# Laying the expert shares out by neighbouring tokens, keeping block sums in PSUM, and working on both banks of a PSUM pair at once

### What is the reference?

```python
def _moe_ref(x, w_in, w_out):                       # x is 1152 x 512, w_in 512 x 2048
    h = np.maximum(x @ w_in, 0.0)
    return (h * h @ w_out).astype(np.float32)

def _moe2_ref(x, domain_probs, w1, w2):             # 4 experts, w1[e] 512 x 1024
    N, D = x.shape
    E = w1.shape[0]
    p = domain_probs / (domain_probs.sum(-1, keepdims=True) + 1e-09)
    out = np.zeros((N, D), dtype=np.float32)
    for e in range(E):
        h = np.maximum(x @ w1[e], 0.0)
        out += p[:, e:e + 1] * (h @ w2[e])
    return out.astype(np.float32)

def reference(**kwargs):
    attn_out = _attn_ref(**attn_kwargs)             # q, k, v: 2 x 8 x 576 x 64
    B, H, S, D = attn_out.shape
    x = np.ascontiguousarray(attn_out.transpose(0, 2, 1, 3)).reshape(B * S, H * D)
    x = _moe_ref(x=x, **moe_kwargs)
    return _moe2_ref(x=x, **moe2_kwargs)
```

### Which lines change?

1. Shares: `probs` is laid out so that a partition holds nine neighbouring tokens of each expert (`[128, EXPERTS, TILES]`), instead of tokens 128 apart. `shares_row` is then written by one DMA with nine neighbouring values (36 bytes) at a time, instead of four DMAs of single values.
2. Sums: `block_sum` writes its sum back to PSUM, in place, and `block_of_sum` weights it from there into `h_raw`; before, both worked in SBUF on `h_raw`.
3. Pairs: the seeds, the copies of M5 and of the third total, `block_from`, `block_sum` and `add_part` work on both banks of a pair in one instruction of 576 elements (`both(pair)`) instead of two of 288, and those who wait for them wait for the pair.
4. Order on DVE: `form_low` of the out-products 3, 4 and 5 is moved behind the last `add_part` of the step, to the beginning of the next step, around `block_form(n - 1, M4)`; `add_part(m, 0)` stands behind `block_form(n, M5)`.

The diff, cut to its core (the cuts left out only renumber semaphore counts):

```diff
@@ -33,7 +33,7 @@
     B, PAIRS, _, S = qt.shape
     DH = P // 2
     N, D = B * S, PAIRS * P
-    EXPERTS = probs.shape[2]
+    EXPERTS = probs.shape[1]
...
@@ -188,9 +188,9 @@
             return at(name, shape, offset)
         ident = little("ident", [P, P])
-        p_raw = little("p_raw", [P, TILES, EXPERTS])
+        p_raw = little("p_raw", [P, EXPERTS, TILES])
         p_sum = little("p_sum", [P, 3, TILES])
-        p_norm = little("p_norm", [P, TILES, EXPERTS])
+        p_norm = little("p_norm", [P, EXPERTS, TILES])
...
@@ -440,6 +440,19 @@
         def part_count(n, j, u):
             return 14 * n + 2 * j + u + 1
+
+        def acc_count(n, j):
+
+            return FORMS * n + j + 1
+
+        def low_count(n, k):
+
+            j = OUT_ORDER.index(k)
+            return FORMS * n + (j if n == 0 else [0, 1, 2, 4, 5, 3, 6][j]) + 1
+
+        def both(pair):
+
+            return ps[:, pair:pair + 2, 0:HT]
...
@@ -586,12 +599,10 @@
             load_a(1)
             load_b(1)
             sp.wait_ge(s_p, 4)
-            for e in range(EXPERTS):
-                sp.dma_start(shares_row[e, :].rearrange("(i p) -> p i", p=P), p_norm[:, :, e],
-                             allow_slow_non_contiguous=True).then_inc(s_row, 16)
+            sp.dma_start(shares_row[:, :].rearrange("e (p i) -> p e i", p=P), p_norm[:, :, :]).then_inc(s_row, 16)
             load_a(2)
             load_b(2)
-            sp.wait_ge(s_row, 16 * EXPERTS)
+            sp.wait_ge(s_row, 16)
...
@@ -904,50 +915,50 @@
                     act.wait_ge(s_sq, tile_count(t, q, u))
                     nc.scalar.activation(dst, src, ACT.Copy).then_inc(s_h_hi, 1)
-            def first_seed(n, u):
-
-                act.wait_ge(s_in, in_count(n, M1, u))
+            def first_seed(n):
+
+                act.wait_ge(s_in, in_count(n, M1, 1))
                 if n == 0:
                     act.wait_ge(s_h_lo, 8 * BLOCKS1)
                 elif n == 1:
-                    act.wait_ge(s_h21, u + 1)
-                else:
-                    act.wait_ge(s_acc, part_count(n - 2, 2, u))
-                nc.scalar.activation(ps[:, PAIR2 + u, 0:HT], ps[:, PAIR1 + u, 0:HT], ACT.Copy).then_inc(s_seed1, 1)
-
-            def second_seed(n, u):
-
-                act.wait_ge(s_in, in_count(n, M6, u))
+                    act.wait_ge(s_h21, 1)
+                else:
+                    act.wait_ge(s_acc, acc_count(n - 2, 2))
+                nc.scalar.activation(both(PAIR2), both(PAIR1), ACT.Copy).then_inc(s_seed1, 1)
+
+            def second_seed(n):
+
+                act.wait_ge(s_in, in_count(n, M6, 1))
                 if n == 0:
                     act.wait_ge(s_h_lo, 8 * BLOCKS1)
                 elif n == 1:
-                    act.wait_ge(s_c12, u + 1)
-                else:
-                    act.wait_ge(s_acc, part_count(n - 2, 6, u))
-                nc.scalar.activation(ps[:, PAIR3 + u, 0:HT], ps[:, PAIR2 + u, 0:HT], ACT.Copy).then_inc(s_seed2, 1)
-
-            def fifth_product(n, u):
-
-                act.wait_ge(s_in, in_count(n, M5, u))
+                    act.wait_ge(s_h12, 1)
+                else:
+                    act.wait_ge(s_acc, acc_count(n - 2, 6))
+                nc.scalar.activation(both(PAIR3), both(PAIR2), ACT.Copy).then_inc(s_seed2, 1)
+
+            def fifth_product(n):
+
+                act.wait_ge(s_in, in_count(n, M5, 1))
                 if n > 0:
-                    act.wait_ge(s_fc_lo, FORMS * (n - 1) + OUT_ORDER.index(M7) + 1)
-                nc.scalar.activation(h_raw[:, C12, u, :], ps[:, PAIR1 + u, 0:HT], ACT.Copy).then_inc(s_m5, 1)
-
-            def third_total(n, u):
-
-                act.wait_ge(s_in, in_count(n, M7, u))
+                    act.wait_ge(s_fc_lo, low_count(n - 1, M7))
+                nc.scalar.activation(h_raw[:, C12, :, :], both(PAIR1), ACT.Copy).then_inc(s_m5, 1)
+
+            def third_total(n):
+
+                act.wait_ge(s_in, in_count(n, M7, 1))
                 if n > 0:
-                    act.wait_ge(s_fc_lo, FORMS * (n - 1) + OUT_ORDER.index(M6) + 1)
+                    act.wait_ge(s_fc_lo, low_count(n - 1, M6))
                     act.wait_ge(s_tc, 4 * (n - 1) + 4)
-                nc.scalar.activation(h_raw[:, C22, u, :], ps[:, PAIR2 + u, 0:HT], ACT.Copy).then_inc(s_u3, 1)
+                nc.scalar.activation(h_raw[:, C22, :, :], both(PAIR2), ACT.Copy).then_inc(s_u3, 1)
...
@@ -1264,14 +1271,14 @@
             def shares():
                 dve.wait_ge(s_p_in, 16)
-                nc.vector.tensor_reduce(p_sum[:, 0, :], p_raw[:, :, :], AX.X, ALU.add).then_inc(s_p, 1)
+                nc.vector.tensor_reduce(p_sum[:, 0, :], p_raw[:, :, :].rearrange("p e i -> p i e"), AX.X, ALU.add).then_inc(s_p, 1)
                 dve.wait_ge(s_p, 1)
                 nc.vector.tensor_scalar(p_sum[:, 1, :], p_sum[:, 0, :], 1e-9, None, ALU.add).then_inc(s_p, 1)
                 dve.wait_ge(s_p, 2)
                 nc.vector.reciprocal(p_sum[:, 2, :], p_sum[:, 1, :]).then_inc(s_p, 1)
                 dve.wait_ge(s_p, 3)
                 nc.vector.tensor_tensor(p_norm[:, :, :], p_raw[:, :, :],
-                                        p_sum[:, 2, :].unsqueeze(2).to_broadcast([P, N // P, EXPERTS]),
+                                        p_sum[:, 2, :].unsqueeze(1).to_broadcast([P, EXPERTS, TILES]),
                                         ALU.mult).then_inc(s_p, 1)
             def second_sum(t, u):
...
@@ -1341,41 +1348,44 @@
                 else:
                     nc.vector.tensor_tensor(y[:, dt, tok], src, y[:, dt, tok], ALU.add).then_inc(s_y, 1)
-            def block_from(n, q, u):
+            def weighted(n, q, pair):
+
+                return nc.vector.scalar_tensor_tensor(
+                    out=h_raw[:, q, :, :], in0=both(pair), scalar=0.0,
+                    in1=share_of(n, q).unsqueeze(1).to_broadcast([P, 2, HT]), op0=ALU.max, op1=ALU.mult)
+
+            def block_from(n, q):
                 k, pair, s_h = (M2, PAIR1, s_h11) if q == C11 else (M4, PAIR2, s_h21)
-                dve.wait_ge(s_in, in_count(n, k, u))
-                if u == 0:
-                    dve.wait_ge(s_share[n % 2], 16 * (n // 4 + 1))
-                    if n > 0 and q == C11:
-                        dve.wait_ge(s_tc, 4 * (n - 1) + 3)
-                        dve.wait_ge(s_fc_lo, FORMS * (n - 1) + OUT_ORDER.index(M5) + 1)
-                    elif n > 0:
-                        dve.wait_ge(s_fc_lo, FORMS * n)
-                nc.vector.scalar_tensor_tensor(out=h_raw[:, q, u, :], in0=ps[:, pair + u, 0:HT], scalar=0.0,
-                                               in1=share_of(n, q), op0=ALU.max, op1=ALU.mult).then_inc(s_h, 1)
-
-            def block_sum(n, q, u):
+                dve.wait_ge(s_in, in_count(n, k, 1))
+                dve.wait_ge(s_share[n % 2], 16 * (n // 4 + 1))
+                if n > 0 and q == C11:
+                    dve.wait_ge(s_tc, 4 * (n - 1) + 3)
+                    dve.wait_ge(s_fc_lo, low_count(n - 1, M5))
+                elif n > 0:
+                    dve.wait_ge(s_fc_lo, FORMS * n)
+                weighted(n, q, pair).then_inc(s_h, 1)
+
+            def block_sum(n, q):
                 k, pair, s_copy, s_total = (M5, PAIR1, s_u3, s_c22) if q == C22 else (M3, PAIR3, s_m5, s_c12)
-                dve.wait_ge(s_in, in_count(n, k, u))
-                dve.wait_ge(s_copy, 2 * n + u + 1)
-                nc.vector.tensor_tensor(h_raw[:, q, u, :], ps[:, pair + u, 0:HT], h_raw[:, q, u, :], ALU.add)\
-                    .then_inc(s_total, 1)
+                dve.wait_ge(s_in, in_count(n, k, 1))
+                dve.wait_ge(s_copy, n + 1)
+                if q == C22:
+                    dve.wait_ge(s_m5, n + 1)
+                nc.vector.tensor_tensor(both(pair), both(pair), h_raw[:, q, :, :], ALU.add).then_inc(s_total, 1)
             def block_of_sum(n, q):
-                s_total, s_h = (s_c22, s_h22) if q == C22 else (s_c12, s_h12)
-                dve.wait_ge(s_total, 2 * n + 2)
-                nc.vector.scalar_tensor_tensor(out=h_raw[:, q, :, :], in0=h_raw[:, q, :, :], scalar=0.0,
-                                               in1=share_of(n, q).unsqueeze(1).to_broadcast([P, 2, HT]),
-                                               op0=ALU.max, op1=ALU.mult).then_inc(s_h, 1)
+                pair, s_total, s_h = (PAIR1, s_c22, s_h22) if q == C22 else (PAIR3, s_c12, s_h12)
+                dve.wait_ge(s_total, n + 1)
+                weighted(n, q, pair).then_inc(s_h, 1)
             def block_form(n, k):
                 if k == M5:
                     dve.wait_ge(s_h12, n + 1)
-                    dve.wait_ge(s_fc_lo, FORMS * n + OUT_ORDER.index(M1) + 1)
+                    dve.wait_ge(s_fc_lo, low_count(n, M1))
                     dst, a, b = C11, C12, C11
                 elif k == M7:
                     dve.wait_ge(s_h22, n + 1)
...
@@ -1398,16 +1408,16 @@
```

(152 more changed lines are left out.)

### What did one profiled run look like?

The page is one execution under the profiler, slowest core; times in us unless marked ns, Lnnn a source line. Parts: engine busy times, 40 slices in busy tenths (PEclk is TensorE's granted clock), DMA queues, the critical chain, the costliest instruction groups (busy, mean ns, idle before and its releaser), DMA issues.

```text
span 688.8 us, 13005 instructions
## 1 busy us (share of the span) xinstructions
PE 608.8 (88%) x4858; PEld 588.8 (85%) x4858; DVE 525.3 (76%) x948; ACT 298.0 (43%) x623; POOL 407.5 (59%) x286
## 2 busy tenths in 40 slices
PE   8899995089999999668999999889889989989977
PEld 6799994089999998668899889889889889988966
DVE  6884965036757787898977887897897897898795
ACT  2785633122433544424534543544443453453413
POOL 4798700283252389967667757856856766775300
PEclk9999999589999999999999999999999999999998
DMA  8833009521120110011021012101102101100004
GB/s 257 260 127 112 1 1 4 59 96 62 40 73 12 62 62 0 1 62 62 19 79 62 24 39 80 56 24 62 62 1 79 62 18 62 63 1 1 1 10 129
DMA packets 21646, 39.41 MB, mean 57 GB/s; under 512 B 6864, under 2 KB 7120, under 8 KB 21584
## 3 DMA queue, kind: packets, MB, share of 16 engines
q1 hardware_dynamic: 21504, 38.43, 21.0%
q10 hardware_dynamic: 80, 0.15, 0.1%
HBM read 36.19 MB, written 2.38 MB: 56 GB/s over the span
## 4 chain that ended last, share of the span: by engine, by line
PE 56%; DVE 29%; DMA 6%; issue 4%; ACT 2%; SPq 2%; POOL 1%; ACTq 0%; DVEq 0%
PE ps L1760 18%; PE ps L1762 17%; PE ps L1761 17%; DVE fc_lo L1398 10%; DVE h_raw L1392 9%; DVE acc L1415 6%; DMA raw_a<-in_wa 3%; DMA k_buf<-in_k 2%; ACT fc_hi L959 2%; DVE acc L1413 1%; PE ps L1748 1%; SPq L590 1%; PE ps L1903 1%; DVE t_form L1229 1%; DVE h_raw L1363 1%
## 5 line engine op out<-in xcount | busy, mean ns | idle before, releaser
L1760 PE MATMUL ps<-xf_hi,wa_hi 128*128 128x288 f32 x672 | 202.9, 302 | 26.7 <-DVE acc L1415 8.5
L1761 PE MATMUL ps<-xf_lo,wa_hi 128*128 128x288 f32 x672 | 198.8, 296 | 0.0
L1762 PE MATMUL ps<-xf_hi,wa_lo 128*128 128x288 f32 x672 | 198.2, 295 | 0.0
L1760 PEld LDWEIGHTS ps<-xf_hi,wa_hi 128*128 128x128 f32 x672 | 126.5, 188 | 34.4 <-DVE acc L1415 12.7
L959 ACT ACTIVATE fc_hi<-h_raw 128x576 fp32r<-128x576 f32 x112 | 75.8, 679 | 184.1 <-DVE h_raw L1392 116.5
L1760 PE MATMUL ps<-fc_hi,wc_hi 128*128 128x288 f32 x448 | 135.6, 303 | 11.2 <-DVE acc L1415 7.8
L1761 PE MATMUL ps<-fc_lo,wc_hi 128*128 128x288 f32 x448 | 132.7, 296 | 0.0
L1762 PE MATMUL ps<-fc_hi,wc_lo 128*128 128x288 f32 x448 | 132.1, 295 | 0.0
L1762 PEld LDWEIGHTS ps<-xf_hi,wa_lo 128*128 128x128 f32 x672 | 127.1, 189 | 0.0
L1761 PEld LDWEIGHTS ps<-xf_lo,wa_hi 128*128 128x128 f32 x672 | 126.8, 189 | 0.0
L1398 DVE TENSOR_TENSOR fc_lo<-h_raw,fc_hi 128x576 fp32r<-128x576 f32 x112 | 108.1, 966 | 16.4 <-ACT fc_hi L959 15.8
(11 more groups left out here) (112 smaller groups left out, 978.8 us busy)
## 6 DMA issues: line engine op xcount, KB each, us to landing
raw_a<-in_wa SPq DMA_DIRECT2D x48, 256.0 KB, 3.7
raw_c<-in_wc SPq DMA_DIRECT2D x16, 512.0 KB, 4.1
raw_b<-in_wb SPq DMA_DIRECT2D x8, 512.0 KB, 4.3
q_buf<-in_q SPq DMA_DIRECT2D x8, 288.0 KB, 4.2
share<-shares_row SPq DMA_DIRECT2D x8, 288.0 KB, 3.3
result<-rows_out SPq DMA_DIRECT2D x12, 192.0 KB, 2.3
k_buf<-in_k SPq DMA_DIRECT2D x15, 144.0 KB, 3.9
v_loc<-in_v_near SPq DMA_DIRECT2D x4, 512.0 KB, 4.2
```

The costliest lines, as they stand in the source:

```text
L1760: nc.tensor.matmul(dst, a_hi, b_hi, start=first, stop=False, skip_group_check=True)
L1761: nc.tensor.matmul(dst, a_hi, b_lo, start=False, stop=False, skip_group_check=True)
L1762: return nc.tensor.matmul(dst, a_lo, b_hi, start=False, stop=last, skip_group_check=True)
```

### How long did it take before?

| | before |
|---|---|
| median of 3 runs (lowest to highest) | 691.26 us (688.33 to 691.91) |
| profiled execution: time, span | 690.58 us, 688.8 us |
| mean granted TensorE clock in it | 0.974 |
| busy: PE, DVE, ACT, POOL | 608.8, 525.3, 298.0, 407.5 us |
| DMA packets, under 512 B | 21646, 6864 |
| the four writes of `shares_row` (L590): issued, issue to landing | 102.2 to 103.9 us, 17.3 / 21.1 / 26.7 us (min, median, max) |
| `raw_a` loads, 256 KB each: median issue to landing | 3.7 us |
| PE busy in the stretch of experts, 370 to 650 us | 260.93 of 280 us |

### What was expected?

It took the late weights in the first MLP and PE's waits for DVE's sums in the expert loop to set the time: 691.3 - 23 (write) - 2 (clock) - 2 (loop) = 664 us, range 655 to 673 us.

### What happened to the run time?

Change in run time: +4.8%.

| | before | after |
|---|---|---|
| median (lowest to highest) | 691.32 us (688.33 to 691.91) | 724.88 us (720.5 to 725.34) |
| ratio, 95% interval | | 1.048 (1.043 to 1.053) |
| profiled execution: time, span | 690.58, 688.8 us | 720.5, 718.7 us |
| busy: PE, DVE, ACT, POOL | 608.8, 525.3, 298.0, 407.5 us | 620.9, 541.8, 289.5, 394.9 us |
| PE busy in a stretch of the experts (370 to 650 us before, 340 to 640 us after) | 260.93 of 280 us | 247.18 of 300 us |

The account below looks back on a forecast made before the run.

Parts of the forecast that it names:

- The write of the shares: First MLP: one write takes some 3 us, weights land at about 111 instead of 133.5 us; 23 us saved.
- The 2 us for the clock: First MLP: a short gap may spare PE's fall to half clock for its first 5 us of matmuls; about 2 us.
- Two low halves of about 0.9 us leave DVE's path to the sum that frees PE: Expert loop: moving them shortens PE's waits for DVE's sums; waiting for whole pairs gives most of that back.
- the rival to its forecast: Expert loop: M2's wait and a late first hidden block cost 1.8 us in each of 15 steps, 693 us; slower 0.03.
- 0.9 us of new wait for the seed against 1.2 us less waiting for sums: Expert loop: 0.3 us saved in each of about 14 steps, some 2 us after losses at the end.
- A pair in one instruction of some 0.74 us replaces 0.81 us: Expert loop, DVE's path to the sum that frees PE: one instruction for both banks takes 0.74 us instead of 0.81 us.

Follow-up runs that it names:

- ScalarE's order mended: Single write, single banks, low halves of out-products 3 and 4 behind block_from C11, ScalarE's last two weight roundings behind the next first seed: 658.42 us, 0.9563 of the kernel before.

### Why was the prediction wrong?

The forecast was 664 us, faster by 27 us; the kernel took 724.9 us, slower by 33.6 us. The main cause is the move of three low halves to the start of the next step: made alone, beside the single write, it cost 40 us (707.7 against 667.5 us), because these instructions stand in VectorE's queue ahead of the first hidden block, which a product in PE's fixed order (M5) waits for, and last 1.5 to 1.8 us there instead of 0.8 to 1.1 us.

- **The write of the shares: right.** It was priced at 23 us less waiting and 2 us of clock. The kernel with the new layout and the single write alone took 667.5 us, 25.8 us under the kernel before on the same chip. In the changed kernel the single write landed in 3.1 us, the weights behind it 5.4 us after their issue instead of 22.4 us, and PE's gap shrank from 28.0 to 4.2 us, by 23.8 us. The 2 us for the clock were not earned as reasoned: the short gap didn't spare the fall. Behind it matmuls started every 0.32 us, and not every 0.17 us, for 3 us, where they had for 4.3 us before (the prediction read 5 us), which is worth some 0.6 us.
- **"Two low halves of about 0.9 us leave DVE's path to the sum that frees PE": right by itself.** With the move alone PE's waits for those sums halved, from 16.2 to 7.8 us.
- **What the moved halves do at their new place: the step that failed.** The prediction took two low halves of 0.9 us out of their old place and charged nothing in its sum for where they went. It named a late first hidden block only in the rival to its forecast, at 1.8 us a step together with the seed, which would give 693 us, with 0.03 for any slower kernel. The wait before M5 was 2.4 us in each of 12 steps, 28.7 us in all, besides 15.7 us for the seed (ScalarE's copy of M1's banks, which must be taken before M2 adds to them). In 7 of 13 steps the clock also fell to its lower level behind that wait (a granted clock of 0.66 over 5 us), 1.5 us more. A step of the expert loop went from 24.9 us to 28.4 or 29.9 us. The rival had the right mechanism and was too small, since it didn't price the instructions beside GpSimd: a low half of 1.53 us, two of some 1.8 us and a difference of blocks of 1.65 us, 6.8 us in a row. With the hidden block weighted ahead of the last two of them, the kernel took 0.984 instead of 1.048 of the time before, 44 us less.
- **The length is GpSimd's doing.** With GpSimd's instructions in the expert loop cut to an eighth of their columns, VectorE's instructions with two inputs in SBUF fell from 1309 and 1164 ns to 784 and 755 ns, and those with an input in PSUM stayed at 746 to 754 ns. Under that cut the move cost nothing (636.0 with it, 637.1 us without it). The trace of the kernel before had this to be read: the same `fc_lo` instruction took 0.76 us in some places and 1.10 us in others (at 512.34 us, say), and the latter stood beside GpSimd instructions that had begun earlier. Where the two began together, it was GpSimd's that was long, 1.90 us where others took 1.3 us:

```profile
505.89 1.90 POOL L675 TENSOR_TENSOR wa_lo<-raw_a,wa_hi 128x512 fp32r<-128x512 f32 x1 [1.93 <-ACT wa_hi L862]
505.90 0.74 DVE L1398 TENSOR_TENSOR fc_lo<-h_raw,fc_hi 128x576 fp32r<-128x576 f32 x1
...
511.50 4.86 POOL L675 TENSOR_TENSOR wa_lo<-s_form,wa_hi 128x512 fp32r<-128x512 f32 x3 [1.93 <-ACT wa_hi L862]
```

The Trainium skill, page "SBUF — State Buffer", section "Who interferes with whom", gives the pair of ports that VectorE and GpSimd share as the only place of contention. No row shows a port; that only instructions with two SBUF inputs became longer agrees with it.
- **"0.9 us of new wait for the seed against 1.2 us less waiting for sums": wrong in the balance.** The size of the seed's wait was about right (0.8 us a step where the low halves were put back, 1.3 us in the changed kernel). But the rest of the change, without the move, cost 14 us over the single write alone, where the term of the sum had some 2 us of gain. Taking the pairs apart gave 4 us by the ratios (0.5 us a step, 7 us, by the traces) for the seed copied as a pair, and 8 us for something that the prediction left out: the sums of out-products, made whole, were also put elsewhere between VectorE's other instructions, so that the difference for M6 came 0.8 us later. Split into single banks in the new places they gained nothing (0.978 of the time before with and without the split); back in the old places the kernel took 0.967 of it, and a step was as long as before the change.
- **"A pair in one instruction of some 0.74 us replaces 0.81 us": right, and little.** The sum of both banks took 0.75 us on VectorE, that of one after the other 0.81 us.
- **The sums kept in PSUM** were given no term. Alone they were worth nothing (0.9644 against 0.9637 of the time before). With two low halves late, ScalarE's order mended and VectorE as busy as TensorE, they were worth 7 us (651.7 against 658.4 us), of which some 4.5 us show in the steps.

The parts add up: -25 us for the write, +40 us for the move, +14 us for the pairs and the new order of the sums, some 4 us for both together. What of those 4 us is the clock stays open: in the profiled runs 7 of 13 steps of the changed kernel had a stretch of half clock and 2 of 13 of the kernel with the move alone, but that kernel's other runs were 3 to 6 us longer at a lower mean clock (0.972 to 0.974 against 0.984).

### What carries over to other kernels?

When an instruction is moved out of a critical stretch of an in-order queue, price it at its new place: what stands behind it there, when that is needed, and what another engine does to its length; VectorE's instructions with two SBUF inputs took up to 1.8 us here beside GpSimd's, where they took 0.76 us alone. When PE's wait moves to the next producer in line (VectorE's sums, then ScalarE's seed), follow it: moving two low halves behind the first hidden block gained nothing until ScalarE's order was mended too, and sums in PSUM nothing until VectorE was full, but all three with the single write took 0.946 of the time before (651.7 against 688.4 us). The length of a step in the trace told apart gains of 0.2 to 0.5 us a step that the medians of four runs hardly did. Merging two bank-wise instructions into one saved 0.06 us on VectorE here and took away both an overlap and two places where they could stand.

### What did the hardware show that was not expected?

- What GpSimd's work costs VectorE is worth nearly as much to the whole kernel as this change: the kernel with the single write went from 667.5 to 637.1 us, 27 us by the ratios, when GpSimd's instructions in the experts were cut to an eighth of their columns. PE waited for GpSimd nowhere in the loop, with or without the cut; its 16.2 us of waits for VectorE's sums fell to 0.9 us. The low halves of weights are incomplete there, so this is a bound and no version.
- In the changed kernel a wait of 2.5 us before M5 was followed by some 3.4 us of matmuls at half clock (worked out from a granted clock of 0.66 over 5 us) in 7 of 13 steps, and not in the others. With the move alone a wait of up to 2.4 us stood in all 13 steps, and 2 had such a stretch. With the wait gone (the hidden block weighted early) the granted clock was 1.00 from 340 to 640 us.
- Four DMA writes of single fp32 values, 4608 in all, took 17 to 27 us to land and held the loads behind them for 22 us; one write of 512 pieces of 36 bytes took 3.1 us.
